# Two heads' local scores in one matmul over zero-padded keys, and one semaphore for each output tile

## The diff under test

Four things are changed.

- From the second batch on (`u >= PAIRS`), k is loaded twice over: head 0's rows in plane 1 and head 1's in plane 2, the other halves of both planes zero. One matmul of 128 rows and 2 x 32 key columns gives a window's scores for both heads: 24 matmuls in place of 48. The scores' layout turns from head, group, key in two banks to group, head, key in one.
- The load of q and k becomes three loads in these units, and the sum over four positions three reductions. The buffers are rearranged to make room: `qkd` shares its place with `prob_d`, and `prob` is gone, since the scaled scores stay in PSUM.
- The stores of the output tiles have a semaphore for each tile, and each writer waits for its own tile's store; their position among the group loads is `+ 0.5` in place of `+ 1`.
- ScalarE's `copy_up` of unit 0 stands at -0.4 from its visit, in place of +0.9.

```diff
+        if name == "copy_up" and u == 0:
+
+            late = -0.4
...
-        qk_sb = cut(2 * S).rearrange("p (a s) -> p a s", a=2)
-        qkd = cut(2 * SD).rearrange("p (a s) -> p a s", a=2)
+        qk_sb = cut(3 * S).rearrange("p (a s) -> p a s", a=3)
...
+        qkd_or_prob = cut(DJ * SD)
+        qkd = qkd_or_prob[:, 0:2 * SD].rearrange("p (a s) -> p a s", a=2)
+        prob_d = qkd_or_prob.rearrange("p (j k) -> p j k", j=DJ)
...
+        score_by_group = bank(4)[:, 0:2 * TG * TW].rearrange("p (g h k) -> p g h k", g=TG, h=2)
...
-        out_stored = [sem(f"out_stored{i}") for i in range(JP)]
+        out_stored = [[sem(f"out_stored{jp}_{i}") for i in range(4)] for jp in range(JP)]
...
+        def wait_for_store(eng, v, i):
+
+            s, p = v // VPS, pair_of(v)
+            if first_of_tiles(v) and s and p % FP < JP:
+                eng.wait_ge(out_stored[p % FP][i], 16 * s)
...
-                sp.dma_start(qk_sb, qk[u]).then_inc(qk_in, 16)
+                if u < PAIRS:
+                    sp.dma_start(qk_sb[:, 0:2, :], qk[u]).then_inc(qk_in, 16)
+                    return
+                sp.dma_start(qk_sb[:, 0, :], qk[u, :, 0, :]).then_inc(qk_in, 16)
+                for h in range(2):
+                    rows = slice(D * h, D * (h + 1))
+                    sp.dma_start(qk_sb[rows, 1 + h, :], qk[u, rows, 1, :]).then_inc(qk_in, 16)
...
-                        steps.append((done(VPS * s + UPS + jp, e) + 1, ("OUT", s, jp, i)))
+                        steps.append((done(VPS * s + UPS + jp, e) + 0.5, ("OUT", s, jp, i)))
...
+                if u == PAIRS:
+                    pe.wait_ge(zeros_made, 3)
                 for t in range(TG * TI):
                     g, i = t // TI, t % TI
+                    if padded(u):
+                        mm = pe.matmul(score_by_group[TW * i:TW * (i + 1), g, :, :], qk_sb[:, 0, Q0[t]:Q0[t] + TW],
+                                       qk_sb[:, 1:3, K0[t]:K0[t] + TW], start=True, stop=True)
+                        continue
                     for h in range(2):
...
+                ge(dve, down_turned, u)
...
-                ge(dve, down_scored, u)
-                dve.tensor_reduce(qkd, four, AX_X, ALU.add).then_inc(qk_summed, 1)
+                if padded(u):
+                    dve.tensor_reduce(qkd[:, 0, :], four[:, 0], AX_X, ALU.add)
+                    dve.tensor_reduce(qkd[0:D, 1, :], four[0:D, 1], AX_X, ALU.add)
+                    dve.tensor_reduce(qkd[D:P, 1, :], four[D:P, 2], AX_X, ALU.add).then_inc(qk_summed, 1)
...
-                dve.tensor_tensor(prob, score_l, lrc.unsqueeze(3).to_broadcast([P, 2, TG, TW]),
-                                  ALU.mult).then_inc(local_scaled, 1)
+                dve.tensor_tensor(score, score, each_key(lrc, u), ALU.mult).then_inc(local_scaled, 1)
                 dve.wait_ge(local_scaled, u + 1)
-                dve.transpose(prob_t.rearrange("p h g q -> p (h g q)"),
-                              prob.rearrange("p h g k -> p (h g k)")).then_inc(local_turned, 1)
+                if padded(u):
+                    turn = dve.transpose(prob_t, score.rearrange("p g h k -> p (g h k)"))
+                else:
+                    for h in range(2):
+                        turn = dve.transpose(prob_t[:, TG * TW * h:TG * TW * (h + 1)], score[:, h].rearrange("p g k -> p (g k)"))
+                turn.then_inc(local_turned, 1)
```

More of the change, by code:

```diff
@@ L526, in build @@
         vd = cut(2 * P, TD).rearrange("p (k c) -> p k c", k=2)
-        prob = cut(2 * TG * TW).rearrange("p (h g k) -> p h g k", h=2, g=TG)
-        prob_t = cut(2 * TG * TW).rearrange("p (h g q) -> p h g q", h=2, g=TG)
-        prob_d = cut(DJ * SD).rearrange("p (j k) -> p j k", j=DJ)
+        prob_t = cut(2 * TG * TW)
+        qkd_or_prob = cut(DJ * SD)
+        qkd = qkd_or_prob[:, 0:2 * SD].rearrange("p (a s) -> p a s", a=2)
+        prob_d = qkd_or_prob.rearrange("p (j k) -> p j k", j=DJ)
         prob_dt_all = cut(2 * DJ * P + 88, TD)
@@ L536, in build, with padded, score_l, by_rows @@
         dnb, dsum, drc = (cut(DJ) for _ in range(3))
-        lmax, lrc = (cut(2 * TG).rearrange("p (h g) -> p h g", h=2) for _ in range(2))
+        lmax, lrc = (cut(2 * TG) for _ in range(2))
         score_d = bank(6)[:, 0:DJ * SD].rearrange("p (j k) -> p j k", j=DJ)
-        score_l = psum[:, 512 * 4:512 * 6].rearrange("p (h c) -> p h c", h=2)[:, :, 0:TG * TW].rearrange(
+        score_by_head = psum[:, 512 * 4:512 * 6].rearrange("p (h c) -> p h c", h=2)[:, :, 0:TG * TW].rearrange(
             "p h (g k) -> p h g k", g=TG)
+        score_by_group = bank(4)[:, 0:2 * TG * TW].rearrange("p (g h k) -> p g h k", g=TG, h=2)
+        def padded(u):
+            return u >= PAIRS
+        def score_l(u):
+            return score_by_group if padded(u) else score_by_head
+        def by_rows(t, u):
+            return t.rearrange("p (g h) -> p g h", h=2) if padded(u) else t.rearrange("p (h g) -> p h g", h=2)
+        def each_key(t, u):
+            return by_rows(t, u).unsqueeze(3).to_broadcast([P, TG, 2, TW] if padded(u) else [P, 2, TG, TW])
+        def qk_count(u):
+            return 16 * min(u + 1, PAIRS) + 48 * max(u + 1 - PAIRS, 0)
+        def prob_of(u):
+            return prob_t.rearrange("p (g h q) -> p h g q", g=TG, h=2) if padded(u) else prob_t.rearrange(
+                "p (h g q) -> p h g q", h=2, g=TG)
         turned_d = psum[0:TD, 512 * 6:512 * 8].rearrange("p (k c) -> p k c", k=2)[:, :, 0:DJ * P]
@@ L546, in build @@
         dmax, dsum_eps = (bank(6)[:, DJ * (SD + i):DJ * (SD + i + 1)] for i in range(2))
-        lsum, lsum_eps = (bank(4)[:, 400 + 2 * TG * i:400 + 2 * TG * (i + 1)].rearrange("p (h g) -> p h g", h=2)
-                          for i in range(2))
+        lsum, lsum_eps = (bank(4)[:, 400 + 2 * TG * i:400 + 2 * TG * (i + 1)] for i in range(2))
         w12 = w12_t[:, :].rearrange("p (s f w k c) -> p s f w k c", s=2, f=F1, w=2, k=KD)
@@ L738, in in_the_last_layer, with wait_for_tiles @@
             return v % VPS >= UPS
-        def wait_for_tiles(eng, v):
+        def wait_for_store(eng, v, i):
+            s, p = v // VPS, pair_of(v)
+            if first_of_tiles(v) and s and p % FP < JP:
+                eng.wait_ge(out_stored[p % FP][i], 16 * s)
+        def wait_for_tiles(eng, v, i):
             s, p = v // VPS, pair_of(v)
@@ L748, in wait_for_tiles @@
                 ge(eng, h2_lo, 7 * (p - 1))
-                if s and p % FP < JP:
-                    eng.wait_ge(out_stored[p % FP], 64 * s)
+                wait_for_store(eng, v, i)
         def h2_source(p, e):
@@ L890, in store_out @@
                 j, t = 2 * jp + i // 2, HALF * (2 * s + i % 2)
-                sp.dma_start(out_t[j * P:(j + 1) * P, t:t + HALF], tile_set(v)[i]).then_inc(out_stored[jp], 16)
+                sp.dma_start(out_t[j * P:(j + 1) * P, t:t + HALF], tile_set(v)[i]).then_inc(out_stored[jp][i], 16)
             run = {"PIECE": load_piece, "QK": load_qk, "V4": load_v4, "V": load_v, "GATE_RAW": load_gate_raw,
@@ L917, in _ @@
                     store_out(*step[1:])
-            for i in range(JP):
-                sp.wait_ge(out_stored[i], 64 * SUPER)
+            for jp in range(JP):
+                for i in range(4):
+                    sp.wait_ge(out_stored[jp][i], 16 * SUPER)
         @block.tensor
@@ L937, in scores @@
                 mm.then_inc(down_scored, 1)
+                if u == PAIRS:
+                    pe.wait_ge(zeros_made, 3)
                 for t in range(TG * TI):
                     g, i = t // TI, t % TI
+                    if padded(u):
+                        mm = pe.matmul(score_by_group[TW * i:TW * (i + 1), g, :, :], qk_sb[:, 0, Q0[t]:Q0[t] + TW],
+                                       qk_sb[:, 1:3, K0[t]:K0[t] + TW], start=True, stop=True)
+                        continue
                     for h in range(2):
                         rows = slice(D * h, D * h + D)
-                        mm = pe.matmul(score_l[TW * i:TW * (i + 1), h, g, :], qk_sb[rows, 0, Q0[t]:Q0[t] + TW],
+                        mm = pe.matmul(score_by_head[TW * i:TW * (i + 1), h, g, :], qk_sb[rows, 0, Q0[t]:Q0[t] + TW],
                                        qk_sb[rows, 1, K0[t]:K0[t] + TW], start=True, stop=True)
@@ L964, in values @@
                         mm = pe.matmul(bank(4 + i)[D * h:D * (h + 1), PV + TQ * g:PV + TQ * (g + 1)],
-                                       v_sb[rows, g, D * h:D * (h + 1)], prob_t[rows, h, g, own:own + TQ],
+                                       v_sb[rows, g, D * h:D * (h + 1)], prob_of(u)[rows, h, g, own:own + TQ],
                                        start=True, stop=True)
@@ L1208, in qk_sum @@
                     return
-                dve.wait_ge(qk_in, 16 * (u + 1))
-                ge(dve, down_scored, u)
-                dve.tensor_reduce(qkd, four, AX_X, ALU.add).then_inc(qk_summed, 1)
+                dve.wait_ge(qk_in, qk_count(u))
+                if padded(u):
```

(26 more changed lines are left out.)

## The program it belongs to

```python
q_d = q.reshape(B, H, Sd, factor, D).mean(axis=3)   # k_d, v_d alike
out_up = np.repeat(sm_attn(q_d, k_d, v_d), factor, axis=2)
mask = np.abs(pos[:, None] - pos[None, :]) < factor
scores = scale * np.matmul(q, k.transpose(0, 1, 3, 2))
scores = np.where(mask, scores, -1000000000.0)
...
x = out_up + out_local                               # heads side by side: 2304 x 512
x = ((x @ w1) * (x @ w2)) @ w3 @ w_out               # d_ff 1024
h = np.maximum(np.maximum(x @ u1, x @ u2), x @ u3)   # d_ff 768
return h @ u_out
```

## Baseline

| what | value |
|---|---|
| time, median of 3 runs | 679.85 us (679.46 to 681.42) |
| the profiled execution's own time | 679.17 us |
| its span | 677.4 us |
| PE (TensorE matmul) busy | 670.3 us, 99% |
| VectorE busy | 394.7 us, 58% |
| ScalarE busy | 268.4 us, 40% |
| GpSimd busy | 354.8 us, 52% |
| DMA queue 1, share of 16 engines | 76.8% |
| granted TensorE clock | full in all 40 slices |
| chain that ended last | PE 96%, DMA 1%, POOL 1% |

### Profiler output for the unedited kernel

How to read it: one execution, slowest core, us unless ns; L and a number is a source line. 1 busy time by engine, 2 the same in 40 slices (tenths; PEclk the granted TensorE clock), 3 DMA queues, 4 the chain that set the end, 5 groups by cost and what they waited for, 6 DMA issues and landing times.

```text
span 677.4 us, 16898 instructions
## 1 busy us (share of the span) xinstructions
PE 670.3 (99%) x6848; PEld 643.3 (95%) x6848; DVE 394.7 (58%) x749; ACT 268.4 (40%) x590; POOL 354.8 (52%) x375
## 2 busy tenths in 40 slices
PE   9999999999999999999999999999999999999998
PEld 8787989999999999999999999999999999999998
DVE  5455655646644654366434574676666766766673
ACT  5474434434543344466445462222431233312231
POOL 5899668856995344554344452233761235803341
PEclk9999999999999999999999999999999999999999
DMA  9795469899757759868999798978399674997632
GB/s 305 239 309 157 148 191 290 246 288 272 238 153 241 251 169 382 297 225 293 327 357 362 249 355 321 414 272 291 115 402 328 235 261 130 362 358 239 238 118 93
DMA packets 91324, 178.21 MB, mean 263 GB/s; under 512 B 8176, under 2 KB 40176, under 8 KB 90480
## 3 DMA queue, kind: packets, MB, share of 16 engines
q1 hardware_dynamic: 91248, 177.14, 76.8%
HBM read 135.69 MB, written 41.42 MB: 261 GB/s over the span
## 4 chain that ended last, share of the span: by engine, by line
PE 96%; DMA 1%; POOL 1%; ACT 0%; DVE 0%; issue 0%; SPq 0%; DVEq 0%
PE psum L925 29%; PE psum L927 28%; PE psum L926 28%; PE psum L964 2%; PE psum L942 2%; PE psum L935 2%; PE psum L952 1%; PE psum L973 1%; DMA xy<-wa 1%; POOL product_split L1706 0%; POOL weights_split L1706 0%; ACT weights_split L1480 0%; POOL attention L1710 0%; ACT psum L1485 0%; DVE weights_split L1199 0%
## 5 line engine op out<-in xcount | busy, mean ns | idle before, releaser
L1706 POOL TENSOR_TENSOR second_split<-xy,second_split 128x384 fp32r<-128x384 f32 x99 | 104.3, 1073 | 154.3 <-ACT second_split L1480 154.3
L925 PE MATMUL psum<-second_split,weights_split 128*128 128x384 f32 x402 | 134.8, 335 | 0.6 <-issue 0.6
L926 PE MATMUL psum<-second_split,weights_split 128*128 128x384 f32 x402 | 134.3, 334 | 0.0
L927 PE MATMUL psum<-second_split,weights_split 128*128 128x384 f32 x402 | 134.3, 334 | 0.0
L925 PE MATMUL psum<-weights_split 128*128 128x384 f32 x278 | 93.4, 336 | 0.0
L927 PE MATMUL psum<-weights_split 128*128 128x384 f32 x278 | 92.9, 334 | 0.0
L926 PE MATMUL psum<-weights_split 128*128 128x384 f32 x278 | 92.9, 334 | 0.0
L1706 POOL TENSOR_TENSOR weights_split<-xy,weights_split 128x384 fp32r<-128x384 f32 (+1 forms) x64 | 72.7, 1154 | 16.8 <-ACT weights_split L1480 16.7
L925 PEld LDWEIGHTS psum<-second_split,weights_split 128*128 128x128 f32 x402 | 75.4, 188 | 1.9 <-issue 1.5
L926 PEld LDWEIGHTS psum<-second_split,weights_split 128*128 128x128 f32 x402 | 75.5, 188 | 0.0
L927 PEld LDWEIGHTS psum<-second_split,weights_split 128*128 128x128 f32 x402 | 75.5, 188 | 0.0
(11 more groups left out here) (149 smaller groups left out, 1401.9 us busy)
## 6 DMA issues: line engine op xcount, KB each, us to landing
weights_split<-weights_stream SPq DMA_DIRECT2D x39, 768.0 KB, 5.4
weights_split<-weights_stream SPq DMA_DIRECT2D x54, 512.0 KB, 6.3
weights_split<-gate_weights_stream SPq DMA_DIRECT2D x105, 256.0 KB, 4.9
weights_stream<-attention SPq DMA_DIRECT2D x48, 256.0 KB, 3.6
xy<-wa SPq DMA_DIRECT2D x40, 256.0 KB, 4.9
weights_stream<-attention SPq DMA_DIRECT2D x24, 384.0 KB, 3.7
attention<-qk SPq DMA_DIRECT2D x15, 576.0 KB, 4.7
weights_split<-weights_stream SPq DMA_DIRECT2D x6, 1152.0 KB, 5.0
```

The costliest lines, as they stand in the source:

```text
L925: pe.matmul(out, lhs[:, 0], rhs[:, 0], start=first, stop=False, skip_group_check=read_between)
L926: pe.matmul(out, lhs[:, 0], rhs[:, 1], start=False, stop=False, skip_group_check=read_between)
L927: return pe.matmul(out, lhs[:, 1], rhs[:, 0], start=False, stop=last, skip_group_check=read_between)
L1706: return pool.tensor_tensor(out, full, high.bitcast(F32), ALU.subtract)
```

## Forecast, written ahead of the run

The prediction took TensorE, busy 99% of the span, to bound the kernel. From 679.85 us it took 2.0 for the padded keys, 1.3 for the copy and zero for the store semaphores: 676.5 us, range 674.2 to 680.6.

## Timing with the edit

Change in run time: -0.58%.

The changed kernel takes 677.07 us (median of 14 runs, 675.29 to 678.47), the kernel before, timed beside it, 680.38 us (677.29 to 684.41). The ratio is 0.9942, with a 95% interval of 0.9925 to 0.9958: 0.58% faster, 3.9 us. The forecast was 676.5 us within 674.2 to 680.6.

A forecast was written before the change was run, and what follows sets the result against it.

The forecast's parts named there:

- That TensorE sets the end: Whole kernel: TensorE, 96% of the chain that ended last, bounds it; only its own time or rare waits move the end.
- The copy: ScalarE's copy of unit 0, moved ahead of two high copies, removes TensorE's 1.61 us wait at 24.60; counted as 1.3 us saved.
- The finer store semaphores: At the output tiles' stores: they release VectorE and ScalarE, not TensorE, so they save zero.
- The padded keys: Local scores in twelve of sixteen units: 0.95 us becomes about 0.78, saving 0.17 us per unit, 2.0 us in all.
- The reading that half as many records at twice the columns do not halve the time: Local scores: half the issue count does not become half the time, because the padding doubles the streaming.
- The working: Local scores: 48 records of 64 columns at 0.86 ns stream 2.64 us, or 0.66 us over four column tiles side by side.
- VectorE's longer sums: Sum over positions: three reductions add about 0.9 us per unit, but VectorE waits 2.38 us anyway; nothing reaches TensorE.
- The strongest way to the other side: Local scores: column tiles overlap only two ways, about 1.32 us, 0.37 more in each of twelve units, giving 683.0 us.

## Looking back

### Why the prediction was right, and where its terms were not

The change brought 0.58% (680.38 to 677.07 us), and two things carry it: ScalarE's copy ahead of two weight copies, about 1.8 us, and a store semaphore for each output tile, about 1.5 us, each give or take 1.0 us. The third, one matmul for both heads over padded keys, for which most of the work was done, gave nothing that the timing could show. By an estimate about 1 us of the gain is TensorE's granted clock (beside the changed kernel's repeat, the kernel before took 2.6 us more in all its executions and 1.6 us more in those at full clock), which fell in half of the executions of the kernel before (51 of 99 at a mean of 0.994 to 0.997) and in none of 26 of the changed kernel.

- **That TensorE sets the end was right.** It is busy 99% of the span, and only what shortened its own work or its waits counted. The granted clock, which the prediction left out, counted too.
- **The copy was forecast at 1.3 us.** Alone it gave a ratio of 0.9973 to the kernel before (0.9952 to 0.9994), and 0.26%, 1.8 us, on the mean of four pairs with and without it. The step was right and the term too small, by two things. The 1.61 us that TensorE waited were one execution's: in five traces with the old place the same wait was 1.33 to 3.85 us, since the copy stood behind a weight copy whose load lands at another time in each execution, and with the new place it is gone in all traces in which the first batch isn't padded. And with the two longest, 2.20 and 3.85 us, the granted clock fell to half for 3.4 us; with the three of 1.33 to 1.75 us it did not. Among executions at full clock alone the copy is worth 0.9 us.
- **The finer store semaphores were forecast at zero, for they "release VectorE and ScalarE, not TensorE". This step failed.** The shared semaphore held ScalarE's first copy of a third until four stores had landed, 5.15 us in the kernel before, and the instruction behind it in ScalarE's list is the one that empties TensorE's bank. TensorE then stood still: in five executions with the shared semaphore 0.64, 0.00, 1.40, 2.24 and 2.75 us, in five with one for each tile 0.0 us. In timing the part was worth 0.22%, 1.5 us, on the mean of four pairs, and 1.2 us among executions at full clock; left out of the changed kernel alone, the time went back to 680.69 us, level with before (ratio 1.0003). Moving only the stores' position, with the shared semaphore, gave 681.74 us and no gain. The profile called these stops "issue", and I took them for noise.
- **The padded keys were forecast at 2.0 us, 0.17 in each of twelve units.** What TensorE spends was forecast well: 0.78 us against a measured 0.81, where the kernel before has 0.95; so 0.14 us and 1.7 us in sum. The reading that half as many records at twice the columns do not halve the time was right too. The working was not: it put 0.86 ns for a column, 2.64 us in all, over four tiles side by side. With one column tile at a time the loop takes 2.05 us, 0.67 ns for a column, and four tiles overlap 2.5 times; the two errors largely cancel. What failed is the step from TensorE's time to the end. Alone the part measured 1.0006 (0.9986 to 1.0025), and 0.00% on the mean of four pairs, good to 0.15%, where 1.7 us would be 0.25%. Two causes are seen in traces. One is the next point, VectorE's longer sums. The other may be the shared store semaphore: in the traces with it, TensorE's stops at the stores were 2.24 and 2.75 us with padded keys, and 0.00 to 1.40 us in the three without them. With the finer semaphores the padded keys measured 0.15 to 0.2% faster (0.9982 against 1.0002, and 0.9947 against 0.9962), with the shared one slower (1.0006 against 1.0000, and 1.0003 against 0.9973). Each of these steps rests on one or two runs near their uncertainty, and why padded keys should make the stores land later, 250 us on, was not found. How much each takes stays open.
- **VectorE's longer sums were forecast to cost nothing, for VectorE "then waits 2.38 us for a copy anyway". This step failed in part.** In the profiled execution after, it holds for the twelve units: 2.21 us of sums in place of 1.33, and no wait of TensorE for them. But the 2.38 us are one unit's. In another execution of the same kernel q and k landed 2.8 us late, and TensorE waited 1.16 us and, five units on, 0.55 us for VectorE's outputs. By an estimate 1.5 us of that are due to the longer sums, nearly the 1.7 us that the padded keys save in all twelve units. Such waits behind 100 us stand in four of nine traces with padded keys, 0.5 to 1.7 us, and in none of five without. With padding from the second unit on, the time went to 682.18 us and the gain was gone; in a variant of that, TensorE waited 2.9 us for VectorE's outputs in the first batch.
- **The total was right by cancelling.** 1.3 + 2.0 + 0 was forecast; 1.8, about 0 (1.7 at most, by TensorE's own time) and 1.5 is what the runs bear out. That 676.5 lies so near 677.07 is luck.

The strongest way to the other side, column tiles overlapping only two ways for 1.32 us a unit, did not occur; two tiles in turn took about 1.0 us, and four 0.81.

### What to carry to other kernels

A wait on one engine that is off the path is harmless only if nothing behind it in that engine's list is owed to the engine that sets the end: look at the next instruction, and at stops of the bound engine that begin at the same moment, under whatever name. One semaphore for several stores made the first reuse wait for the last landing, 5.15 us here; with one for each buffer that wait was gone, and no run shows a cost of it. A wait that ends with a load has a different length in each execution, so its size in one profile is a sample, and so is the slack behind an instruction that is to grow: 2.38 us of slack in one unit was none in another execution. Look at the granted clock of every execution and not only of the profiled one: a change that removes a long wait of TensorE can also remove a fall of the clock behind it. And several parts of a few tenths of a per cent are told apart only by running their combinations.

### What the runs showed that was not expected

- The granted clock fell to half 1.3 us behind TensorE's wait of 3.85 us (from 27.84 to 31.25 us, with the stores' part alone), near the end of its wait of 2.20 us (from 24.8 to 28.2 us, with the padded keys alone), and in the kernel with 120 extra matmuls in a unit at the ends of stops of 2.17 and 3.62 us. It did not fall behind a stop of 2.94 us in that same kernel. With padding from the second unit on it fell at 99.5 us, 2.4 us after a stop of 0.82 us had ended. So the length of the stop alone does not decide it, and what does was not tested.
- TensorE's stops that the profile calls "issue" are of two kinds. Some are another engine's wait, as above. Others sit in the middle of a loop, and the profile names nothing that they wait for: 0.83 us at 217.08 in the changed kernel's scores, and up to 2.9 us in the loops of the kernel with 120 extra matmuls in a unit, whose trace has eleven stops of over 0.2 us under that name. They change place from kernel to kernel; what makes them was not tested.
- Column tiles under all 128 rows: 48 records (24 fp32 matmuls) took 0.40 us with 32 columns, 0.81 with 64 and 0.87 with 80 when four tiles took turns, and 2.05 us with 64 when each tile's six matmuls stood in a row.
- The kernels with the copy ahead and the stores' part had narrow runs: 675.3 to 678.5 and 676.3 to 678.7 us with padded keys, 677.4 to 680.7 us without; the kernel before had 677.3 to 687.5 us. The clock is a part of that: it fell in 1 of these 38 executions and in 51 of 99 of the kernel before.
